# Loading the dense layer's weights over ACT's DMA queue, in three lots, instead of over SP's

## The chip, the core and the metric

The kernel runs on one core of one Trainium2 chip. The metric is the device time of one execution in microseconds (us); the time given for a kernel is the median of its runs. The engines are named as in the profile: PE (TensorE, matmuls), DVE (VectorE), ACT (ScalarE), POOL (GpSimd) and SP (SyncE, which here issues only DMAs). All DMAs of the core are carried out by the same 16 DMA engines, whichever engine issued them.

## The reference

Three layers follow one another. What is computed, cut short:

```python
# 1. gated linear attention: B, H, S, D = 2, 8, 768, 48
f = sigmoid(f_logit)
for t in range(S):
    state = f[:, :, t, :, None] * state + k[:, :, t] (outer) v[:, :, t]
    y[:, :, t] = q[:, :, t] @ state
x = y as 1536 tokens of 384

# 2. dense layer: w_in 384 x 2048, w_out 2048 x 384
h = x @ w_in
x = (h * tanh(log1p(exp(h)))) @ w_out

# 3. eight experts of 384 -> 1024 -> 384, one per token
e = argmax(x @ w_gate);  gate = softmax(x @ w_gate)[e]
out = gate * (relu(x @ w1[e]) @ w2[e])
```

## The kernel before

**Tiling.** The sequence is cut into chunks of 128 tokens: 12 chunks T (6 for each of 2 batches), three of which make a group of 384 tokens. For each chunk the attention takes these steps: `gate` (the logarithm of the forget gate, in five pieces `GATES` that cover 1, 2, 3, 3 and 3 chunks), `pre` (prefix sums of it on PE, exponentials on ACT), `grow` and `mix` (DVE multiplies k and q by these: tiles `kd`, `qd`, `kh`, each from the loaded tile `qkk`), `scores` (PE, then two masks on DVE, lines 765 and 766), `state`, `y` (PE) and `x` (the result, split in a high and a low part, `xT_hi` and `xT_lo`). Every fp32 matmul of the dense layer is made of three over such parts, and its weights are split the same way: ACT copies a slice to `w_in_hi` or `w_out_hi` (lines 578 and 586), DVE subtracts to get `w_in_lo` or `w_out_lo` (lines 840 and 845).

**Order.** The order of work is written out in lists: `prologue_schedule` (chunk 0's gate, prefix sums, and a flag that chooses a path), `first_schedule` (chunks 0 to 2, a second flag, the start of chunk 3), `body_schedule` (the dense layer, 48 steps of `up` and `down`, with the attention chunks 3 to 11 put between them, and the first splits of weights), `tail_schedule`, then the experts. Each of PE, DVE, ACT and POOL walks through the same lists in order, and does its own part of each item. So an engine that waits in one item holds up all its later items. In the body, chunk 4's `pre`, `grow` and `mix` stand at step 1, ahead of `up` 1 and of `gate_weights` (which multiplies `w_gate` into the turned `w_out`, lines 1374 to 1379).

**Loads.** SP issues all plain DMAs in one written order. `load_qkv(T)` loads chunk T's `qkk` and `vt`; from T = 2 on it first waits until DVE has masked the scores of chunk T - 2 (semaphore `s_am`, line 397), and for `vt` until PE has made chunk T - 2's y (line 400). The dense layer's weights stand between these: `w_in` in quarters (`load_w_in`, 768 KB each), `w_out` in halves (`load_w_out`, 1536 KB each), `w_gate_s` (48 KB) and `w_turned` (3072 KB). The order before is: gate piece 0, constants, gate piece 1, qkv 0, gate pieces 2 to 4, qkv 1, **w_in 0**, qkv 2, **w_gate, w_turned, w_in 1**, qkv 3, **w_out 0, w_in 2, w_in 3, w_out 1**, qkv 4, then clearing of buffers in DRAM (`clear`, `zero`) between qkv 5 to 11, and at last the experts' weights. A load is made of one piece for each contiguous run: a quarter of `w_in` 3 x 128 pieces of 2 KB, a half of `w_out` 8 x 128 of 1.5 KB, `w_turned` 3 x 128 of 8 KB, `w_gate` 3 x 128 of 128 B, `qkk` 128 of 5.5 KB, `vt` 128 of 3 KB.

ACT issues no DMA on the path that this data takes.

Of the kernel before, what the change touches and what calls it, by code (L numbers as in the profile page):

```python
# [16 lines left out]
P = 128  # L17
# [9 lines left out]
DM = H * D  # L27
KC = DM // P
# [8 lines left out]
F1 = 2048  # L37
NF1 = F1 // P
# [65 lines left out]

def prologue_schedule():

    return [("gate", 0), ("gate", 1), ("pre", 0), ("total", 0), ("flag", 0), ("mix", 0)]


def first_schedule():  # L110

    out = [("grow", 0)]
    for T in range(TG):
        out.append(("scores", T))
        if T + 1 < TG:
            out += [("pre", T + 1), ("grow", T + 1), ("mix", T + 1)]
        out += [("gate", FIRST + T), ("state", T, 0), ("y", T), ("x", T)]
        if T:
            out.append(("w_in", T - 1))
    return out + [("total", 1), ("flag", 1), ("pre", TG), ("mix", TG), ("state", TG, 0)]  # L120


# [57 lines left out]
def build(nc, f_in, qkk_in, v_in, w_in, w_out, w_out_t, w_gate, w1, w2, consts, out):  # L180
    ctx = ExitStack()
    with ctx:
# [25 lines left out]
        w_gate_s = sb("w_gate_s", [P, KC, EP])  # L208
# [180 lines left out]
        @block.sync  # L389
        def _(sp):  # L390
            def load_f(k):
                a, b = GATES[k]
                sp.dma_start(nl[:, a:b, 0:DM], f_in[:, a:b]).then_inc(s_f[k], 16)

            def load_qkv(T):
                if T >= 2:
                    sp.wait_ge(s_am, T - 1)
                sp.dma_start(qkk[:, T % 2], qkk_in[:, T]).then_inc(s_q[T % 2], 16)
                if T >= 2:
                    sp.wait_ge(s_y, T - 1)  # L400
                sp.dma_start(vt[:, T % 2].rearrange("p h d -> p (h d)"), v_in[:, T]).then_inc(s_v[T % 2], 16)

            def load_expert(e):
                for m, src in enumerate((w1, w2)):
                    if e == 0:
                        sp.wait_ge(s_xt, NT)
                    else:
                        sp.wait_ge(s_lo, 8 * e - 4 * (1 - m))
                    dst = stage[m][:].rearrange("p (c n) -> p c n", c=(KC, NF2)[m])
                    sp.dma_start(dst, src[e].rearrange("(c p) n -> p c n", p=P)).then_inc(s_w[m], 16)  # L410

            def clear(i):
                n = E * SC // INITS
                rows = disp[i * n * P:(i + 1) * n * P, :].rearrange("(c p) n -> p c n", p=P)
                sp.dma_start(rows, far[:].unsqueeze(1).to_broadcast([P, n, ROW])).then_inc(s_init, 16)

            def zero(i):
                n = NT // ZEROS
                rows = out[i * n * P:(i + 1) * n * P, :].rearrange("(c p) n -> p c n", p=P)
                sp.dma_start(rows, far[:, 0:DM].unsqueeze(1).to_broadcast([P, n, DM])).then_inc(s_zero, 16)  # L420

            def load_w_in(i):
                f = slice(i * F1 // 4, (i + 1) * F1 // 4)
                sp.dma_start(w_in_raw[:].rearrange("p (c f) -> p c f", c=KC)[:, :, f],  # L424
                             w_in.rearrange("(c p) f -> p c f", p=P)[:, :, f]).then_inc(s_win[i], 16)

            def load_w_out(i):
                f = slice(i * NF1 // 2, (i + 1) * NF1 // 2)
                sp.dma_start(w_out_raw[:, f, 0:DM], w_out.rearrange("(c p) n -> p c n", p=P)[:, f]
                             ).then_inc(s_wout[i], 16)  # L430

            load_f(0)
            sp.dma_start(cst[:], consts[:, 0:CONST_FIRST]).then_inc(s_cst, 16)
            load_f(1)
            load_qkv(0)
            for k in range(FIRST, len(GATES)):
                load_f(k)
            load_qkv(1)
            load_w_in(0)
            load_qkv(2)  # L440
            sp.dma_start(w_gate_s[:], w_gate.rearrange("(c p) n -> p c n", p=P)).then_inc(s_wg, 16)
            sp.dma_start(w_turned[:], w_out_t.rearrange("(c p) f -> p c f", p=P)).then_inc(s_wt, 16)
            load_w_in(1)
            load_qkv(3)
            load_w_out(0)
            load_w_in(2)
            load_w_in(3)
            load_w_out(1)
            load_qkv(4)
            sp.wait_ge(s_far, 2)  # L450
            clear(0)
            clear(1)
            load_qkv(5)
            clear(2)
            clear(3)
            load_qkv(6)
            zero(0)
            zero(1)
            for T in range(7, NT):
                load_qkv(T)  # L460
            load_expert(0)
            for i in range(2 * TG):
                sp.wait_ge(s_sc[i], 16 * (NG // 2))
            for e in range(E):
                if e:
                    load_expert(e)
                if e >= 2:
                    sp.wait_ge(s_yo, (e - 1) * SC)
                    sp.wait_ge(s_te, (e - 1) * SB)
                    sp.wait_ge(s_te3, e - 1)  # L470
                    sp.wait_ge(s_tk, e - 1)
                sp.dma_start(xs[:, e % 2], disp[e * CAP:(e + 1) * CAP, :].rearrange("(c p) n -> p c n", p=P)
                             ).then_inc(s_xs[e % 2], 16)
            for i in range(2):
                sp.wait_ge(s_out[i], 16 * (E * SC // 2))
# [41 lines left out]

        @block.scalar
        def _(act):
            def gate(k):  # L520
                a, b = GATES[k]
                x = fb[:, k % 2, 0:(b - a) * DM]
                if k < FIRST:
                    act.wait_ge(s_fb, k + 1)
                else:
                    act.wait_ge(s_fbp, k - FIRST + 1)
                nc.scalar.activation(x, x, ACT.Exp, scale=-1.0).then_inc(s_fe, 1)
                act.wait_ge(s_fe, k + 1)
                nc.scalar.activation(x, x, ACT.Ln, bias=1.0).then_inc(s_fn, 1)
# [114 lines left out]

            def run(items, unsafe, base=0):
                for item in items:
                    if item[0] == "gate":
                        gate(item[1])
                    elif item[0] == "pre":
                        pre(item[1])  # L650
                    elif item[0] == "grow" and not unsafe:
                        grow(item[1])
                    elif item[0] == "mix":
                        mix(item[1])
                    elif item[0] == "scores" and unsafe:
                        general(item[1], base)
                    elif item[0] == "x":
                        x(item[1])
                    elif item[0] == "w_in":
                        split_in(item[1])  # L660
                    elif item[0] == "w_out":
                        split_out(item[1])
                    elif item[0] == "up":
                        up(item[1])
                    elif item[0] == "x2_act":
                        g = item[1]
                        T = g * TG + 1
                        act.wait_ge(s_y2, T + 1)
                        if g >= 2:
                            act.wait_ge(s_sc[T % (2 * TG)], 16 * (g // 2))  # L670
                        nc.scalar.copy(xa[:, T % (2 * TG), 0:DM], acc_bank[1][:, 0:DM]).then_inc(s_xa[1], 1)
                        if g < NG - 1:
                            act.wait_ge(s_xa[0], g + 1)
                            act.wait_ge(s_xa[2], g + 1)
                            if g:
                                act.wait_ge(s_dv, 6 * g - 3)
                            nc.scalar.copy(lg[:], acc[:, :, DM:WO]).then_inc(s_lg, 1)
                    elif item[0] == "gate_weights":
                        act.wait_ge(s_wog, 1)
                        nc.scalar.copy(wog[:], b0).then_inc(s_wogs, 1)  # L680
                        act.wait_ge(s_wogt, 1)
                        nc.scalar.activation(over_gate(w_out_s[0]), wog_turned, ACT.Copy).then_inc(s_wogh, 1)
                    elif item[0] == "choice":
                        g = item[1]
                        act.wait_ge(s_dv, 6 * g + 2)
                        nc.scalar.activation(rt[:, 1], rt[:, 0], ACT.Exp).then_inc(s_es, 1)
                    elif item[0] in ("split", "hi"):
                        split(*item[1:])
# [778 lines left out]
```

## Time and profile before

| | us |
|---|---|
| time, median of 3 runs (lowest, highest) | 490.87 (490.02, 491.44) |
| the profiled execution's own time | 491.68 |
| its span in the profile | 489.9 |
| PE busy | 435.0 (89%) |
| DVE busy | 335.5 (68%) |
| ACT busy | 244.3 (50%) |
| POOL busy | 135.6 (28%) |

The span runs from the first to the last instruction of the profiled execution; 1.8 us of its time lie around it. In the chain of work that ended last PE has 76%, DMA 12%, DVE 4% and SP's queue 2%. The page's slices of 12.2 us show PE busy for two to eight tenths in the first five and for nine tenths from the sixth on, up to a gap at about 310 us, between the dense layer and the experts. The DMA engines are busy for nine tenths or more in the slices three to five and less in the second.

### The profile page before, as it was taken

The page shows a single profiled execution, that of the slowest core. Times are in us where ns is not written, and L with a number is a line of the kernel's source. Part 1 is how long each engine was busy: PE and PEld are TensorE (multiplying, and loading weights), DVE is VectorE, ACT ScalarE, POOL GpSimd, SP SyncE. Part 2 cuts the span into 40 slices and gives each one's busy share as a digit, 9 for nine tenths or more (in the row PEclk, how much of TensorE's full clock was granted, in tenths as well). Part 3 has the DMA queues.
Part 4 walks back from the last instruction along what each step waited for, and adds up shares of the span by engine and source line. Part 5 has one row for each costly group of instructions (what it writes and reads, how often), then busy time and mean ns, then how long its engine had stood idle before and what let it go on. Part 6 is the DMA issues. An engine that isn't in the chain of part 4 may idle for free.

```text
span 489.9 us, 8937 instructions
## 1 busy us (share of the span) xinstructions
PE 435.0 (89%) x3440; PEld 405.5 (83%) x3440; DVE 335.5 (68%) x656; ACT 244.3 (50%) x484; POOL 135.6 (28%) x112
## 2 busy tenths in 40 slices
PE   2576789999999999999999999905999999999993
PEld 1354478999989899889999999805999999999993
DVE  1587459797888666786656888652877867867831
ACT  3182347666655546554556667520644553563420
POOL 0520103324323523214433375140022022022112
PEclk9998979999999999999999999965999999999998
DMA  8489966730031230110070010019276667667100
GB/s 294 176 287 388 385 191 216 246 115 19 0 93 58 85 92 1 41 52 19 34 258 0 3 48 1 0 54 340 91 255 217 227 224 240 216 197 274 59 32 28
DMA packets 31477, 68.00 MB, mean 139 GB/s; under 512 B 2612, under 2 KB 22092, under 8 KB 31040
## 3 DMA queue, kind: packets, MB, share of 16 engines
q1 hardware_dynamic: 29120, 62.57, 37.3%
q0 software_dynamic: 2304, 4.74, 2.6%
q8 instruction: 31, 0.51, 0.4%
q14 instruction: 22, 0.18, 0.1%
HBM read 55.47 MB, written 14.19 MB: 142 GB/s over the span
## 4 chain that ended last, share of the span: by engine, by line
PE 76%; DMA 12%; DVE 4%; issue 3%; SPq 2%; ACT 1%; POOL 0%; POOLq 0%; ACTq 0%; DVEq 0%
PE acc L1260 20%; PE bank L1243 19%; DMA xs<-dispatched 7%; PE bank L1305 7%; PE acc L1305 7%; PE bank L1292 4%; PE bankA L1292 4%; PE bankA L1220 3%; DMA qkk<-in_qk 3%; PE bankA L1158 3%; SPq L424 2%; PE bankA L1243 2%; PE bankA L1140 1%; PE acc L1272 1%; DMA nl<-in_f_logit 1%
## 5 line engine op out<-in xcount | busy, mean ns | idle before, releaser
L495 POOL TENSOR_SCALAR mu<-mu 128x384 f32<-128x384 f32 x64 | 79.7, 1246 | 184.8 <-ACT mu L593 184.7
L859 DVE TENSOR_TENSOR g_raw<-mh,ml 128x384 f32<-128x384 f32 x64 | 36.0, 562 | 50.2 <-ACT ml L601 49.8
L1260 PE MATMUL acc<-w_out_hi,g_hi 128*128 128x392 f32 x192 | 65.8, 342 | 0.7 <-DVE g_lo L872 0.5
L1243 PE MATMUL bank<-xT_hi,w_in_hi 128*128 128x384 f32 x177 | 65.2, 368 | 0.5 <-issue 0.4
L949 DVE TENSOR_TENSOR w_lo<-stage,w_hi 128x768 fp32r<-128x768 f32 x64 | 59.7, 954 | 8.6 <-ACT w_hi L610 8.6
L1260 PE MATMUL acc<-w_out_hi,g_lo 128*128 128x392 f32 x192 | 65.3, 340 | 0.0
L1260 PE MATMUL acc<-w_out_lo,g_hi 128*128 128x392 f32 x192 | 65.3, 340 | 0.0
L514 POOL DMA_INDIRECT out<-xa,tok x24 | 28.5, 1188 | 128.6 <-DVE xa L980 112.4
L1243 PE MATMUL bank<-xT_lo,w_in_hi 128*128 128x384 f32 x177 | 60.1, 339 | 0.0
L1243 PE MATMUL bank<-xT_hi,w_in_lo 128*128 128x384 f32 x177 | 60.0, 339 | 0.0
L603 ACT ACTIVATE g_hi<-g_raw 128x384 fp32r<-128x384 f32 x64 | 33.6, 525 | 47.5 <-DVE g_raw L859 47.5
L593 ACT ACTIVATE mu<-bank 128x384 f32<-128x384 f32 x59 | 28.9, 489 | 51.9 <-PE bank L1243 51.9
L610 ACT ACTIVATE w_hi<-stage 128x768 fp32r<-128x768 f32 x64 | 50.3, 835 | 0.0
L615 ACT ACTIVATE hs_hi<-bank 128x256 fp32r<-128x256 f32 x32 | 12.3, 384 | 74.7 <-PE bank L1292 74.7
L1243 PEld LDWEIGHTS bank<-xT_hi,w_in_hi 128*128 128x128 f32 x177 | 33.6, 190 | 5.7 <-issue 2.2
L863 DVE SCALAR_TENSOR_TENSOR mu<-mu 128x384 f32<-128x384 f32 x64 | 35.4, 553 | 3.7 <-POOL mu L495 3.4
L1260 PEld LDWEIGHTS acc<-w_out_hi,g_hi 128*128 128x128 f32 x192 | 36.1, 188 | 1.6 <-DVE g_lo L872 1.0
L1260 PEld LDWEIGHTS acc<-w_out_hi,g_lo 128*128 128x128 f32 x192 | 36.0, 188 | 0.0
L1260 PEld LDWEIGHTS acc<-w_out_lo,g_hi 128*128 128x128 f32 x192 | 36.0, 188 | 0.0
L872 DVE TENSOR_TENSOR g_lo<-g_raw,g_hi 128x384 fp32r<-128x384 f32 x64 | 35.1, 549 | 0.6 <-ACT g_hi L603 0.6
L601 ACT ACTIVATE ml<-ml 128x384 f32<-128x384 f32 x64 | 33.6, 525 | 2.0
L1243 PEld LDWEIGHTS bank<-xT_lo,w_in_hi 128*128 128x128 f32 x177 | 33.7, 191 | 1.1
(164 smaller groups left out, 1045.9 us busy)
## 6 DMA issues: line engine op xcount, KB each, us to landing
stage<-in_moe_w SPq DMA_DIRECT2D x16, 1536.0 KB, 7.7
qkk<-in_qk SPq DMA_DIRECT2D x12, 704.0 KB, 4.6
dispatched<-far SPq DMA_DIRECT2D x4, 1158.0 KB, 11.3
xs<-dispatched SPq DMA_DIRECT2D x8, 579.0 KB, 7.7
vt<-in_v SPq DMA_DIRECT2D x12, 384.0 KB, 4.1
w_in_raw<-in_moe_w_in SPq DMA_DIRECT2D x4, 768.0 KB, 12.9
w_turned<-in_moe_w_out_turned SPq DMA_DIRECT2D x1, 3072.0 KB, 12.8
w_out_raw<-in_moe_w_out SPq DMA_DIRECT2D x2, 1536.0 KB, 15.0
```

The costliest lines, as they stand in the source:

```text
L495: nc.gpsimd.tensor_scalar(mu[:, n % 2], mu[:, n % 2], E20, None, ALU.min).then_inc(s_um, 1)
L601: nc.scalar.activation(ml[:, n % 2], ml[:, n % 2], ACT.Exp, scale=-1.0).then_inc(s_mr, 1)
L603: nc.scalar.activation(gT[0][:, n % GR], g_raw[:, n % GR], ACT.Copy).then_inc(s_gh, 1)
L610: nc.scalar.activation(wts[e % 2][m][0][:, part], stage[m][:, part], ACT.Copy).then_inc(s_hi, 1)
L859: vec.tensor_tensor(g_raw[:, (n - 1) % GR], mh[:, (n - 1) % 2], ml[:, (n - 1) % 2], ALU.mult).then_inc(s_g, 1)
L863: vec.scalar_tensor_tensor(mu[:, n % 2], mu[:, n % 2], 2.0, mu[:, n % 2], ALU.add, ALU.mult).then_inc(s_n, 1)
L872: vec.tensor_tensor(gT[1][:, slot_], g_raw[:, slot_], gT[0][:, slot_].bitcast(FP32), ALU.subtract).then_inc(s_gl, 1)
L949: vec.tensor_tensor(lo[:, part], stage[m][:, part], hi[:, part].bitcast(FP32), ALU.subtract).then_inc(s_lo, 1)
L1243: last = mm(mlp_bank(n)[:, 0:GN], w[a][:, c, f * P:(f + 1) * P], xT[g % 2][b][:, c], start=(c == 0 and a == b), stop=(c == KC - 1 and a == 1))
L1260: last = mm(acc_bank[j][:, 0:WO], gT[a][:, n % GR, j * P:(j + 1) * P], w[b][:, f], start=(f == 0 and a == b), stop=(f == NF1 - 1 and a == 1))
L1292: last = mm(up_bank[f % 4][:, 0:c1 - c0], w[a][:, kc, (f % NF2) * P:(f % NF2 + 1) * P], xe[b][:, e % 2, kc, c0:c1], start=(kc == 0 and a = ...
L1305: last = mm([b5, b2][n % 2][:, 0:DM], hs[a][:, f, c * P:(c + 1) * P], w[b][:, f], start=(f == 0 and a == b), stop=(f == NF2 - 1 and a == 1))
```

## The change

The weight loads leave SP's list. ACT issues the same eight DMAs in three lots, which are new items in the written order: lot 0 in the prologue, behind `gate` 1; lot 1 behind chunk 0's `x`; lot 2 behind chunk 1's `x` and the first split of `w_in`. Only ACT does something for an item `weights`. SP keeps the loads of the gates, constants, q, k and v, the clearing, and the experts' loads, in their old order. No wait is added or taken away, and the data and semaphores of each DMA are the same.

```diff
 def prologue_schedule():
-    return [("gate", 0), ("gate", 1), ("pre", 0), ("total", 0), ("flag", 0), ("mix", 0)]
+    return [("gate", 0), ("gate", 1), ("weights", 0), ("pre", 0), ("total", 0), ("flag", 0), ("mix", 0)]

 def first_schedule():
...
         if T:
             out.append(("w_in", T - 1))
+        if T < 2:
+            out.append(("weights", T + 1))

 # SP
             load_qkv(1)
-            load_w_in(0)
             load_qkv(2)
-            sp.dma_start(w_gate_s[:], ...)
-            sp.dma_start(w_turned[:], ...)
-            load_w_in(1)
             load_qkv(3)
-            load_w_out(0)
-            load_w_in(2)
-            load_w_in(3)
-            load_w_out(1)
             load_qkv(4)

 # ACT
+            def load_weights(part):
+                if part == 0:
+                    load_w_in(0)
+                    act.dma_start(w_gate_s[:], w_gate.rearrange("(c p) n -> p c n", p=P)).then_inc(s_wg, 16)
+                    act.dma_start(w_turned[:], w_out_t.rearrange("(c p) f -> p c f", p=P)).then_inc(s_wt, 16)
+                elif part == 1:
+                    load_w_in(1)
+                    load_w_out(0)
+                else:
+                    load_w_in(2)
+                    load_w_in(3)
+                    load_w_out(1)
...
-                    if item[0] == "gate":
+                    if item[0] == "weights":
+                        load_weights(item[1])
+                    elif item[0] == "gate":
                         gate(item[1])
```

`load_w_in` and `load_w_out` are the functions of before with `act.dma_start` in place of `sp.dma_start`.

## Rows read from the trace of the kernel before

**Rows 1.** Chain of waits, 15 to 62 us: start, us, what held it.
```profile
34.80 7.72 SPq L424
...
42.56 1.46 SPq L424
...
44.06 1.38 SPq L429
...
45.49 14.47 DMA qkk<-in_qk
```

**Rows 2.** Timeline of DVE: start, duration, line, operation, tiles, [idle before <- releaser].
```profile
25.31 0.69 DVE L756 TENSOR_TENSOR kd<-kd,qkk 128x512 f32<-128x512 f32 x1 [1.88 <-ACT kd L549]
...
39.06 1.35 DVE L731 SCALAR_TENSOR_TENSOR nl<-nl,fb 128x1152 f32<-128x1152 f32 x1
...
59.98 0.69 DVE L756 TENSOR_TENSOR kd<-kd,qkk 128x512 f32<-128x512 f32 x1 [3.68 <-DMA qkk<-in_qk]
...
65.48 0.96 DVE L845 TENSOR_TENSOR w_out_lo<-w_out_raw,w_out_hi 128x768 fp32r<-128x768 f32 x1 [0.44 <-ACT w_out_hi L586]
66.53 0.69 DVE L765 TENSOR_TENSOR at<-bankA,cst 128x512 f32<-128x512 f32 x1
67.14 0.68 DVE L766 TENSOR_TENSOR at<-bankA,cst 128x512 f32<-128x512 f32 x1
```

**Rows 3.** Timeline of PE.
```profile
42.39 0.83 PE L1111 MATMUL acc<-nl,cst 128*32 128x384 f32 x8
...
63.29 1.12 PE L1379 MATMUL acc<-cst,wog 128*128 128x128 f32 x4 [4.67 <-ACT wog L680]
```

**Rows 4.** Stretches A:B: length, busy time of each engine, PEclk, DMA share, GB/s.
```profile
18.50:24.50 6.00, 4.47 (x33) 3.89 (x34) 2.67 (x5) 0.45 (x1) 0.00 (x0) 1.00 0.07 13
30.00:64.00 34.00, 21.35 (x292) 15.31 (x291) 23.11 (x37) 14.69 (x27) 5.25 (x3) 0.93 1.03 379
...
64.00:69.00 5.00, 5.00 (x26) 4.45 (x26) 2.54 (x4) 1.01 (x2) 0.00 (x0) 0.50 0.37 107
70.00:130.00 60.00, 59.99 (x532) 55.28 (x525) 50.17 (x88) 42.19 (x86) 19.60 (x15) 1.00 0.40 132
```

**Rows 5.** Chain of waits, 55 to 92 us.
```profile
64.41 2.01 PE bankA L1158 x16
66.42 3.18 PE bank L1243 x9
69.60 1.70 PE bankA L1220 x56
...
80.72 1.56 PE bank L1243 x9
...
83.88 1.09 PE bankA L1158 x16
```

**Rows 6.** Timeline of ACT.
```profile
16.55 0.60 ACT L549 ACTIVATE kd<-bank 128x512 f32<-128x512 f32 x1 [3.42 <-DVE flag L744]
...
29.48 0.60 ACT L536 ACTIVATE qd<-bank 128x512 f32<-128x512 f32 x1 [0.86 <-PE bank L1140]
...
35.06 1.15 ACT L527 ACTIVATE fb<-fb 128x1152 f32<-128x1152 f32 x1
36.25 1.16 ACT L529 ACTIVATE fb<-fb 128x1152 f32<-128x1152 f32 x1
```

**Rows 7.** Timeline of SP: start and duration of each DMA issue.
```profile
6.72 1.81 SPq L401 DMA_DIRECT2D vt<-in_v  x1
8.57 0.44 SPq L424 DMA_DIRECT2D w_in_raw<-in_moe_w_in  x1
...
27.74 0.77 SPq L441 DMA_DIRECT2D w_gate_s<-in_moe_w_gate  x1
...
34.32 0.44 SPq L429 DMA_DIRECT2D w_out_raw<-in_moe_w_out  x1
```

**Rows 8.** DMAs issued from 5.6 to 8.5 us: count, KB each, us to landing.
```profile
qkk<-in_qk SPq DMA_DIRECT2D x1, 704.0 KB, 11.4
```

More of the change, by code:

```diff
@@ L420, in zero @@
                 sp.dma_start(rows, far[:, 0:DM].unsqueeze(1).to_broadcast([P, n, DM])).then_inc(s_zero, 16)
[L422 to L430, printed above, removed]
             load_f(0)
@@ L438, in _ @@
             load_qkv(1)
-            load_w_in(0)
             load_qkv(2)
-            sp.dma_start(w_gate_s[:], w_gate.rearrange("(c p) n -> p c n", p=P)).then_inc(s_wg, 16)
-            sp.dma_start(w_turned[:], w_out_t.rearrange("(c p) f -> p c f", p=P)).then_inc(s_wt, 16)
-            load_w_in(1)
             load_qkv(3)
-            load_w_out(0)
-            load_w_in(2)
-            load_w_in(3)
-            load_w_out(1)
             load_qkv(4)
@@ L519, in _, with load_w_in, load_w_out @@
         def _(act):
+            def load_w_in(i):
+                f = slice(i * F1 // 4, (i + 1) * F1 // 4)
+                act.dma_start(w_in_raw[:].rearrange("p (c f) -> p c f", c=KC)[:, :, f],
+                             w_in.rearrange("(c p) f -> p c f", p=P)[:, :, f]).then_inc(s_win[i], 16)
+            def load_w_out(i):
+                f = slice(i * NF1 // 2, (i + 1) * NF1 // 2)
+                act.dma_start(w_out_raw[:, f, 0:DM], w_out.rearrange("(c p) n -> p c n", p=P)[:, f]
+                             ).then_inc(s_wout[i], 16)
+            def load_weights(part):
[10 more added lines that the diff above has]
+                    load_w_out(1)
             def gate(k):
```

## The prediction

> **What bounds the kernel now.** I read the page's slices first, then the chain of waits of the opening, then the timelines of the engines that it names. From 70 us on PE is busy without a gap for as long as the dense layer lasts (59.99 of 60 us) [rows 4], so a microsecond won ahead of that point reaches the end, and one won on another engine behind it does not. Ahead of it the chain goes through DMA issue. SP stands in `w_in` 2, `w_in` 3 and `w_out` 1 for 7.72, 1.46 and 1.38 us; only at 45.49 does it come to chunk 4's `qkk`, which lands 14.47 us later [rows 1]. SP's own wait for this load (mask of chunk 2 done) was over soon after 39 us: the mask ends just as the next DVE operation begins, at 39.06 [rows 2]. DVE sits idle for 3.68 us until that tile is there, at 59.98 [rows 2]; PE, behind DVE and ACT, is idle for 4.67 us [rows 3]. A second price follows on PE: the granted clock of 64 to 69 us is 0.50, the lower level, behind this idle time, and 1.00 again from 70 [rows 4]. The same 9 matmuls of an `up` step take 3.18 us there and 1.56 later, the 16 of `scores` 2.01 and 1.09 [rows 5].
>
> **SP's side of the change.** Eight DMAs go from its queue. Chunk 4's `qkk` is then issued at about 39.2 instead of 45.49. How late can it land? Between 30 and 64 us the DMA engines move 379 GB/s [rows 4], and the change adds no bandwidth. But from 18.5 to 24.5 they move 13 GB/s [rows 4], because SP waits for chunk 0's mask with `w_turned` behind it. Lot 0, issued at about 10, puts `w_turned` (3.15 million bytes, 8.3 us at 379 GB/s) into that hole. So even if chunk 4's tile had to wait its turn behind the same bytes as before, it would land at 59.96 - 8.3 = 51.7. Its DVE operation could begin at 59.98 - 3.68 = 56.30. The load is in time by 4.6 us at the worst, and by about 10 if SP's queue gets a share of its own. The DVE wait of 3.68 goes whole.
>
> **What is late next.** Everything from `kd` of chunk 4 moves up by 3.68: `wog`, PE's four transposes (63.29 to 59.61). PE's idle ahead of them shrinks from 4.67 to 1.0, so I take it that the clock stays at the upper level. The transposes take 1.12 [rows 3]; at the ratio of `scores` (1.09 / 2.01) they would take 0.61 if all ran at the lower clock, and as the clock fell around them I take 0.8, a gain of 0.3 (bounds 0 and 0.5). `scores` gain 0.92, `up` 2 gains 1.62 [rows 5]. Then PE meets a new wait, for the masks of chunk 3: DVE's `w_out_lo` moves only by 3.68 + 0.3, from 65.48 to 61.50, ends at 62.46, and the two masks behind it take from 66.53 to 67.82, 1.29 us [rows 2], so until 63.84 with the gap between. PE is through `up` 2 at 59.61 + 0.8 + 1.09 + 1.56 = 63.06 and waits 0.78. The chunk's y starts at 63.84 and not at 69.60 [rows 5]. Sum: 3.68 + 0.3 + 0.92 + 1.62 - 0.78 = 5.7 us. Behind it PE has no idle time to lose the gain to.
>
> **ACT's side.** No row shows a DMA issued by ACT. The nearest are SP's: 0.44 for a quarter of `w_in` and for a half of `w_out`, 0.77 for `w_gate` [rows 7], and, when its queue is backed up, 1.4 to 7.7 each [rows 1]. I take the free ones, with 0.44 for `w_turned` too, which has as many pieces as `w_in`.
> Lot 0: 1.65 us behind `gate` 1. ACT's next operations only have to be done by the flag, and ACT is idle for 3.42 us ahead of 16.55 [rows 6]. Cost nothing; without the cover 1.65.
> Lot 1: 0.88 behind chunk 0's x. ACT is idle for 0.86 ahead of 29.48 [rows 6]: at most 0.1, nothing taken.
> Lot 2: 1.3 us ahead of ACT's gate 4 pair, which runs from 35.06 to 37.41 [rows 6] and would end at 38.7. DVE takes its result up at 39.06 and has done at 40.41 [rows 2]; PE reads that from 42.39 [rows 3]. So 0.35 us are left before DVE feels the lot and 2.0 more before PE does: the lot may last 3.7 us for nothing. What waits behind ACT is DVE's gate 4, its state of chunk 2, then PE's totals.
> Does ACT's queue back up as SP's did? SP was held at 34.80 with `w_turned`, `w_in` 1, qkv 3 and `w_out` 0 ahead, by the code 2048 pieces less the part of `w_turned` already moved; and at 6.72, for 1.81 us [rows 7], with 2048 pieces issued and the first three loads' 512 moved or nearly. It was not held at 34.32 with at most some 1,000. I estimate that holding starts near 1,500 pieces. Lot 1 is 1408 pieces, issued by 29.6. Until lot 2's last DMA at 36.2 the engines move 6.6 x 0.379 = 2.5 MB, of which SP's qkv 3 takes 1.1; the remaining 1.4 are `w_in` 1 and 0.4 of `w_out` 0. Left are 0.6 x 1024, and 768 of lot 2: about 1,380. Bounds: no hold, or the hold of SP's rows, 10.6 for the lot.
>
> The sum against the profiled execution is 491.68 - 5.7 = 486.0. That execution was 0.8 above the median; on the median's scale it is 490.87 - 5.7 = 485.2.
>
> **Rivals.**
> *ACT's queue backs up (the other side).* Lot 2 then lasts up to 7.72 + 1.46 + 1.38 = 10.6 us [rows 1]. It takes 3.7 for nothing, so PE's totals come 6.9 late, and PE is idle long enough to lose its clock once more, which rows 5 price at 0.92 + 1.62. 490.87 - 5.7 + 6.9 + 2.5 = 494.6. The change stops being a gain where the lot lasts 9.4 us (3.7 + 5.7), or some 7 with the clock. For it: four issues of SP were held in this very stretch. Against it: two thirds of the bytes that stood ahead of SP there (`w_turned`, qkv 3) are gone or in the other queue. 7 in 100.
> *A short hold.* Lot 2 lasts 5 to 7 us: 1.3 to 3.3 lost, 486.5 to 488.5. 10 in 100.
> *The clock does not come back.* The idle of 1.0 and the wait of 0.78 keep PE at the lower level, or it falls elsewhere: the gain is 3.7 to 4, 487. 9 in 100.
> *Chunk 1's tiles get late.* Lot 0 adds 3.98 MB beside qkv 1, which landed at 5.70 + 11.4 = 17.1 [rows 8]. If all of lot 0 went first it would land 10.5 later, at 27.6, and DVE wants it at 25.31 [rows 2]: 2.3 lost, 487.5. With even shares it is there by 20. 5 in 100. By the Trainium skill ("DMA: Bandwidth & Descriptors", section "Queues, rings and completion order") each DMA engine takes turns between the queues that have work, which speaks for the even shares; no row here has two such queues in use, and the sum would be as it is.
> *The transfer is hidden anyway, nothing gained.* The DMA engines are full from 30 to 64, so a load that is issued earlier could land no earlier, and other loads would be late in its place: 490.9. Against it stands the hole at 18.5 and the 4.6 us to spare. 7 in 100. This is what the Trainium skill says ("DMA: Bandwidth & Descriptors", section "Issuing engines are not separate DMA queues"): issuing from several engines saves only the sequencer's time, "usually small". By that rule the time would be 490.9. The rows agree on the shared bandwidth but not on small: SP's time in issues here is 10.6 us.
>
> **How the numbers follow.** The forecast has 62 in 100: 485.2, with the bounds of its terms 484.2 (no new mask wait, 0.5 for the transposes) to 486.4. A measurement of this kernel can tell about 0.3%, 1.5 us, from no change. Faster: the forecast, the short hold, the clock and chunk 1's tiles, 86, less 2 for their ends: 84. Same: the hidden transfer and small mixtures, 9. Slower: 7. The range 483.9 to 488.7 leaves out the slow end of the short hold and the last two cases.
>
> **What would show it.** In the profile after: chunk 4's `qkk` issued near 39 and no DVE wait for DMA near 56; DMA busy between 18 and 27; the clock near 60 to 70 us at 1.00; ACT's eight issues at 0.4 to 0.8 us each; PE's y of chunk 3 starting near 63.8. The prediction is wrong if an issue on ACT in lot 2 takes over 3 us, if DVE waits for `qkk` at 25 or 56, or if the clock falls at 60.

## The result and the profile after

The changed kernel takes 486.00 us, the median of 6 runs (484.56 to 487.36); the kernel before takes 490.85 (6 runs, 488.95 to 492.26). The ratio of the runs is 0.9908, with a 95% interval of 0.9888 to 0.9928: by the ratio 4.5 us faster (3.5 to 5.5); the two medians lie 4.85 apart. A second set of 4 runs on another occasion (after_again) gave 484.81 us and a ratio of 0.9913 (0.9891 to 0.9936). The forecast was 485.2 us, a gain of 5.7. The profiled executions, 491.68 and 486.32, are 5.4 apart.

The chain of waits of the kernel after, which answers to [rows 1] and [rows 5]; the lines of the code have moved by 8 to 10:

```profile
38.97 3.21 PE acc L1230 x56
42.19 1.28 PE acc L1121 x8
...
56.57 0.68 DVE kd L766
57.25 0.91 DVE qd L759
...
60.18 0.66 PE acc L1389 x4
60.84 1.09 PE bankA L1168 x16
61.93 1.77 PE bank L1253 x9
63.70 0.59 issue
64.28 1.76 PE bankA L1230 x56
```

The 14.47 us of `DMA qkk<-in_qk` are gone from it. Chunk 4's `kd` starts at 56.57 instead of 59.98, and its neighbours follow; `scores` take 1.09 us (2.01 before), `up` 2 1.77 (3.18 before), and y of chunk 3 starts at 64.28 instead of 69.60. Those 5.3 us are nearly the whole difference of the spans, 489.9 and 484.5.

Stretches of the kernel after, in the columns of [rows 4]:

```profile
18.50:24.50 6.00, 4.58 (x34) 3.68 (x34) 2.56 (x4) 0.58 (x3) 0.49 (x1) 0.57 1.02 423
30.00:64.00 34.00, 24.74 (x313) 17.67 (x308) 25.26 (x40) 15.43 (x27) 4.96 (x3) 0.90 0.79 293
...
64.00:69.00 5.00, 4.71 (x73) 4.55 (x74) 3.46 (x7) 3.91 (x9) 1.75 (x2) 1.00 0.73 186
70.00:130.00 60.00, 59.99 (x494) 55.34 (x491) 50.45 (x89) 40.80 (x82) 18.21 (x14) 1.00 0.35 115
```

From 18.5 to 24.5 us the DMA engines move 423 GB/s where they moved 13, and from 30 to 64 they have time to spare (293 and not 379 GB/s). The granted clock from 64 to 69 us is 1.00 where it was 0.50. PE is as full as before from 70 on. In the slices of the page of before the DMA engines are at eight tenths in the third slice and at nine only in the fourth and fifth, and PE is at nine tenths from the seventh slice on, not the sixth.

ACT's timeline around lot 2, its own operations and its DMA issues (ACTq), to be read with [rows 6]:

```profile
33.49 0.48 ACT L578 CAST xT_hi<-acc 128x384 fp32r<-128x384 f32 x1 [0.90 <-PE acc L1230]
33.50 0.42 ACTq L506 DMA_DIRECT2D w_in_raw<-in_moe_w_in  x1
33.87 0.85 ACT L586 ACTIVATE w_in_hi<-w_in_raw 128x768 fp32r<-128x768 f32 x1
33.95 0.51 ACTq L506 DMA_DIRECT2D w_in_raw<-in_moe_w_in  x1
34.49 0.51 ACTq L511 DMA_DIRECT2D w_out_raw<-in_moe_w_out  x1
35.05 1.16 ACT L535 ACTIVATE fb<-fb 128x1152 f32<-128x1152 f32 x1 [0.33 <-issue]
36.24 1.16 ACT L537 ACTIVATE fb<-fb 128x1152 f32<-128x1152 f32 x1
```

The three issues stretch over 1.5 us, but they begin while ACT still runs the operations written ahead of them. ACT's own idle time between those and the gate pair is 0.33 us.

And the load of chunk 4's tiles, issued at 38.64 by SP:

```profile
qkk<-in_qk SPq DMA_DIRECT2D x1, 704.0 KB, 6.8
```

It lands at 45.4, 11 us ahead of its use, with ACT's queue full beside it.

### The profile page after: what moved, and what is told of

It reads as the page before. It is cut to its first block, busy times and chain, and to the rows that moved or that the text cites. A ratio compares the mean times of both kernels' runs of the same rounds, so it can differ in the third digit from the quotient of the medians.

```text
span 484.5 us, 8937 instructions
## 1 busy us (share of the span) xinstructions
PE 432.3 (89%) x3440; PEld 403.7 (83%) x3440; DVE 335.9 (69%) x656; ACT 244.6 (50%) x484; POOL 136.3 (28%) x112
## 4 chain that ended last, share of the span: by engine, by line
PE 80%; DMA 7%; DVE 5%; issue 4%; ACT 1%; POOL 1%; POOLq 0%; SPq 0%; ACTq 0%; DVEq 0%
PE acc L1270 21%; PE bank L1253 20%; PE bank L1315 7%; PE acc L1315 7%; DMA xs<-dispatched 6%; PE bank L1302 5%; PE bankA L1302 5%; PE bankA L1230 3%; PE bankA L1168 2%; PE bankA L1150 2%; PE bankA L1253 2%; PE bankA L1152 1%; PE acc L1282 1%; DMA nl<-in_f_logit 1%; PE bank L1204 1%
## 5 line engine op out<-in xcount | busy, mean ns | idle before, releaser
L878 DVE TENSOR_TENSOR mh<-bank,mu 128x384 f32<-128x384 f32 x59 | 32.9, 557 | 2.0
## 6 DMA issues: line engine op xcount, KB each, us to landing
w_turned<-in_moe_w_out_turned ACTq DMA_DIRECT2D x1, 3072.0 KB, 17.7
```

## The experiments

The change does two things at once: it gives the weights a queue of their own, and it moves `w_turned` into a stretch in which the DMA engines did nothing. The worst case of the prediction, one queue and the moved bytes, says that the second alone would do; the rival is that the queue does it. The first two kernels take each alone. All ratios are to the kernel before, run beside each experiment.

**Only the free stretch (e1_hole_only).** SP issues everything, as before, with two loads moved up:

```diff
             load_w_in(0)
+            sp.dma_start(w_gate_s[:], ...)
+            sp.dma_start(w_turned[:], ...)
             load_qkv(2)
-            sp.dma_start(w_gate_s[:], ...)
-            sp.dma_start(w_turned[:], ...)
             load_w_in(1)
```

> The kernel before, with one change in SP's list: w_gate and w_turned stand ahead of qkv 2 (behind w_in 0) instead of behind it. No DMA is issued by ACT. So w_turned is moved in the stretch in which the DMA engines had nothing to do, but all loads still share SP's one queue. Theory (the free DMA time alone is enough): SP is no longer held for long at w_in 2, chunk 4's qkk is issued near 41 and lands by 52.5, ahead of 56.5 where DVE wants it; DVE's wait of 3.68 us is gone, the clock stays up from 60 us on; 485 to 487 us, as with the change. Rival (a queue of its own for q, k and v is what it takes): qkk still lands after 57 and the time is 489 to 491.

Measured: 485.52 us (4 runs), ratio 0.9905 (0.9868 to 0.9942), as fast as with the change within what these runs resolve. SP's timeline, the DMA's time to landing, and chunk 4's `kd`, which shows no idle time ahead of it:

```profile
34.80 1.74 SPq L424 DMA_DIRECT2D w_in_raw<-in_moe_w_in  x2
36.59 1.33 SPq L429 DMA_DIRECT2D w_out_raw<-in_moe_w_out  x1
39.11 4.42 SPq L398 DMA_DIRECT2D qkk<-in_qk  x1
...
qkk<-in_qk SPq DMA_DIRECT2D x1, 704.0 KB, 14.1
...
56.72 0.69 DVE L756 TENSOR_TENSOR kd<-kd,qkk 128x512 f32<-128x512 f32 x1
```

The three weight loads that held SP for 10.6 us hold it for 3.1. The tile still stands behind all of them, and is held at 39.11 too, but lands at 53.2: late beside the changed kernel's 45.4, and early enough for DVE, which wants it near 56.5. No wait of DVE for `qkk` is left in this trace. So moving the bytes is sufficient for the gain. The second queue adds nothing that these runs can tell; the interval of four runs leaves room for 1.8 us either way.

**Only the second queue (e2_queue_only).**

```diff
 # ACT, part == 0
                     load_w_in(0)
-                    act.dma_start(w_gate_s[:], ...)
-                    act.dma_start(w_turned[:], ...)
 # SP
             load_qkv(2)
+            sp.dma_start(w_gate_s[:], ...)
+            sp.dma_start(w_turned[:], ...)
             load_qkv(3)
```

> The changed kernel, with w_gate and w_turned given back to SP at their old place behind qkv 2; the other weights stay with ACT. So there are two queues, but the free stretch of 18 to 24 us stays unused. If two queues alone are enough: chunk 4's qkk is issued near 39 and, sharing the DMA engines with ACT's queue, lands by 50; 485.5 to 488 us, where a hold of ACT in lot 2 may last some us (its queue drains more slowly beside w_turned) and up to 3.7 us of it cost nothing. If the free DMA time is what counts: qkk lands at 57 or later, behind the same bytes as before, DVE waits for it, and the time is 489.5 to 491.

Measured: 492.71 us (10 runs), ratio 1.0047 (1.0029 to 1.0065): slower than before, outside both expectations. The profiled execution, 489.85 us, is the fastest of the ten, so its rows show a mechanism and not the full size. ACT's timeline, and PE's longest wait behind it:

```profile
33.28 1.70 ACTq L508 DMA_DIRECT2D w_in_raw<-in_moe_w_in  x1
35.01 6.27 ACTq L513 DMA_DIRECT2D w_out_raw<-in_moe_w_out  x1
41.33 1.16 ACT L535 ACTIVATE fb<-fb 128x1152 f32<-128x1152 f32 x1 [7.28 <-issue]
...
PE acc L1121 <- DVE nl L741: 3.6, 1, 3.6
...
qkk<-in_qk SPq DMA_DIRECT2D x1, 704.0 KB, 11.8
```

Chunk 4's tile is in time here too: issued at 38.06, 11.8 us to landing, so 49.9. But ACT is held in the third issue of lot 2 for 6.27 us. Lot 2 lasts from 32.84 to 41.28, 8.4 us; the prediction gave it 3.7 for nothing, which leaves 4.7, of which PE shows 3.6. This is the prediction's rival of the other side, brought about by leaving `w_turned` in the busy stretch. It accounts for the loss of the gain: y of chunk 3 starts at 67.68 here, 3.4 us behind the changed kernel. It does not account for a time above that of before, since in this trace that y is 1.9 us ahead of before's 69.60; what the other nine executions lose beyond it no trace shows.

**A fuller ACT queue (e3_turned_late).**

```diff
                 if part == 0:
                     load_w_in(0)
-                    act.dma_start(w_gate_s[:], ...)
-                    act.dma_start(w_turned[:], ...)
                 elif part == 1:
+                    act.dma_start(w_gate_s[:], ...)
+                    act.dma_start(w_turned[:], ...)
                     load_w_in(1)
```

> The changed kernel, with w_gate and w_turned in lot 1 instead of lot 0: ACT's queue is given 2176 pieces in lot 1 and 1792 more in lot 2. Theory (ACT is held, as SP was, when some 1,500 pieces are outstanding): w_in 2 in lot 2 is held until w_turned has gone, the lot lasts 8 to 10 us instead of 1.5, ACT's gate 4 and all that hangs on it come late; of the hold 3.7 us are free and PE loses its clock once more; 491 to 495 us, slower than before. Rival (ACT's queue holds nobody, a DMA issue on ACT costs 0.5 us whatever is outstanding): 486 to 487 us, or 489 to 491 if only the unused DMA time counts.

Measured: 497.75 us (4 runs), ratio 1.0169 (1.0107 to 1.0231). The direction is that of the theory, the size is beyond it:

```profile
32.74 8.17 ACTq L506 DMA_DIRECT2D w_in_raw<-in_moe_w_in  x1
40.95 2.70 ACTq L506 DMA_DIRECT2D w_in_raw<-in_moe_w_in  x1
43.68 3.75 ACTq L511 DMA_DIRECT2D w_out_raw<-in_moe_w_out  x1
...
PE acc L1121 <- DVE nl L741: 10.0, 1, 10.0
```

The lot lasts 14.7 us, not 8 to 10, as each later issue is held again; that SP's loads and clearing take DMA time beside it is likely, but was not tried apart. 14.7 - 3.7 = 11.0 stands against the 10.0 that PE waits.

**All eight loads in lot 0 (e4_all_at_once).**

```diff
                 if part == 0:
                     ...
-                elif part == 1:
                     load_w_in(1)
                     load_w_out(0)
-                else:
                     load_w_in(2)
                     load_w_in(3)
                     load_w_out(1)
 # first_schedule
-        if T < 2:
-            out.append(("weights", T + 1))
```

> The changed kernel, with all eight weight loads in lot 0, none later: 4352 pieces issued by ACT from 9.4 us on. Theory (held near 1,500 pieces): ACT stands in the issues until w_turned and w_in 1 are through, to about 30 us, before it can make chunk 0's exponentials; its kd of chunk 0 comes near 31 instead of 16; 500 to 508 us. Rival (no hold on ACT): about 486 us.

Measured: one run, 500.22 us. ACT's longest issues and PE's wait for chunk 0:

```profile
12.79 3.40 ACTq L509 DMA_DIRECT2D w_out_raw<-in_moe_w_out  x1
16.22 11.10 ACTq L504 DMA_DIRECT2D w_in_raw<-in_moe_w_in  x2
27.36 1.47 ACTq L509 DMA_DIRECT2D w_out_raw<-in_moe_w_out  x1
...
PE bankA L1164 <- DVE kd L762: 17.7, 1, 17.7
```

As expected, so far as one run can tell. ACT stands in DMA issues until 28.8 us, PE waits 17.7 instead of 4.8 to 5 for chunk 0's `kd`. The two quarters of `w_in` are held longest, with 2,560 pieces issued ahead of them.

**What the clock is worth (e5_busy_wait, e8_busy_wait_short).** The kernel before, with needless matmuls while PE waits; 8 of them in the first kernel, 4 in the second:

```diff
+            def fill(bank, n):
+                for _ in range(n):
+                    mm(bank[:, 0:DM], c_("after"), nl[:, 0, 0:DM], start=True, stop=True)
...
                         last.then_inc(s_wog, 1)
+                        fill(b2, 8)
                         pe.wait_ge(s_wogs, 1)
```

> The kernel before, with 8 needless 128x384 matmuls into a free bank put between w_gate's product and the wait for wog, so PE is busy for about 3.8 of the 4.67 us in which it waited ahead of 63.29. DVE's wait for chunk 4's qkk stays. Theory (the lower clock of 62 to 69 us follows from that idle time, and is worth 0.3 + 0.92 + 1.62 less a new mask wait of 0.75): granted clock 1.00 from 62 to 69, chunk 3's y starts near 67.5 instead of 69.6; 488.5 to 489.2 us, a ratio near 0.996. Rival (the clock falls there for another reason, or the extra matmuls do not count as work): the clock stays at 0.5 and the time at 490.9.

Measured: 489.31 us (10 runs), ratio 0.9986 (0.9969 to 1.0004): by itself inconclusive. In the trace the granted clock from 64 to 69 us is 1.00 and y of chunk 3 starts at 67.62, as the theory had it. But the fills took 5.43 us, not 3.8, and left 0.37 of PE's wait, so in an execution whose tile lands earlier they would hold PE up; that was not seen in a trace. So they were halved:

> As e5_busy_wait, with 4 needless matmuls (2.7 us) instead of 8 (5.4), so they cannot hold PE up where qkk lands earlier. Theory (the clock is worth about 2 us of the change's gain where the wait is long enough to lose it): 487.8 to 489 us, ratio 0.995 to 0.998, y of chunk 3 two us earlier than without. Rival (the clock is worth nothing on the median): ratio 0.999 to 1.001.

Measured: 488.10 us (12 runs), ratio 0.9954 (0.9935 to 0.9974), by the ratio 2.3 us (1.3 to 3.2). Its chain of waits, its stretch behind the wait, and DVE's wait:

```profile
59.96 0.04 DVE kd L756
...
63.27 0.66 PE acc L1384 x4
63.93 1.09 PE bankA L1158 x16
65.02 1.77 PE bank L1247 x9
...
67.37 1.76 PE bankA L1220 x56
```
```profile
64.00:69.00 5.00, 4.41 (x81) 3.87 (x81) 3.13 (x6) 2.49 (x6) 1.17 (x1) 1.00 0.60 174
...
DVE kd L756 <- DMA qkk<-in_qk: 3.6, 1, 3.6
```

The tile comes as late as ever (`kd` at 59.96, and 59.98 before), DVE waits 3.6 us for it, and yet y of chunk 3 starts at 67.37 instead of 69.60. That is the clock alone, since the wait for the load is unchanged: 2.2 us in the trace, less the mask wait that comes in at once. PE's granted clock stays at 1.00 where it fell to 0.50.

**Was the first profile of before a usual one (e7_before_look).** The kernel before once more, without an edit.

> The kernel before, unchanged, profiled a second time. All theories: DVE waits for chunk 4's qkk near 56 to 60 us again. Theory (the sum was made against an execution that lay 0.8 to 2 us above the usual): the wait for qkk, or an earlier step of the opening, is 1 to 2 us shorter here, and the granted clock from 64 to 69 us may be nearer 1. Rival (the forecast's excess over the measured gain is in the changed kernel alone): the opening looks as in the first profile, within 0.3 us.

Measured: 491.33 us, again above the median. From its chain of waits and its stretches:

```profile
44.75 15.17 DMA qkk<-in_qk
...
64.37 2.01 PE bankA L1158 x16
66.38 3.08 PE bank L1243 x9
69.46 1.69 PE bankA L1220 x56
```

The part that the sum was made of looks as in the first profile: `kd` starts at 59.94, DVE waits 3.98 us for it, `scores` take 2.01 and y starts 0.14 us earlier; SP gets to the load 0.7 us sooner, but it lands at the same time. That speaks for the rival, but does not settle it, as both profiles caught the same kind of execution. The mean granted clock is on record for 48 executions of the kernel before that ran beside the experiments. 32 of them have 0.951 to 0.956, with a median of 490.0 us; 13 have 0.964 to 0.966, with a median of 491.2; three lie between. Both profiled executions (0.965) are like the 13. Within each of the three sets of runs these are the longer ones too, by 0.2, 1.9 and 0.7 us. No profile of the unedited kernel before shows the commoner kind, so what differs in it is open.

The traces of other kernels of this study show two things that vary by themselves. In e2, e3 and e5 the second piece of the gates lands about 2 us earlier than in before (DVE waits 5.3 to 5.4 us for pieces 0 and 1, and 7.5 in before), but chunk 0's `kd` only starts 1.0 to 1.2 us earlier. And from PE's last `down` step of the dense layer to the end, work that the change does not touch, before and after take 175.8 and 175.7 us, a second trace of the unedited changed kernel (after_again) 174.3. Neither was tried by an experiment.

**The lower clock that is left (e6_busy_opening, e9_busy_opening_short).** The changed kernel's first chain above has chunk 2's y at 3.21 us, chunk 3's at 1.76, and the granted clock from 39 to 42 us is 0.50: the opening runs in part at the lower clock. For chunk 0's scores the clock column is no guide: it reads 1.00 from 18.5 to 24.5 us before and 0.57 after, and the scores take 2.08 us in both. Here the durations have to tell. The same fills are put in PE's idle time, 7, 3 and 3, and then 3, 1 and 2 of them:

```diff
                     elif item[0] == "scores":
+                        if item[1] == 0:
+                            pe.wait_ge(s_mx, 1)
+                            fill(b0, 7)
                         scores(item[1])
+                        if item[1] == 2:
+                            sums_read(2, False)
+                            fill(b0, 3)
                     elif item[0] == "state":
                         state(*item[1:])
+                        if item[1] == 2:
+                            fill(b0, 3)
```

> The changed kernel, with 13 needless 128x384 matmuls in PE's idle stretches of the opening: 7 ahead of chunk 0's scores (about 16 to 19.5 us), 3 behind chunk 2's scores and 3 behind its state. Theory (the low clock at 20 to 24 and 39 to 44 us follows from PE's idle time, and PE is on the chain there): chunk 0's scores take 1.1 instead of 2.08 us, chunk 2's y 1.8 instead of 3.21; 481.5 to 484 us. Rival (the chain of the opening runs through DVE and ACT, so that PE's faster matmuls win under 1 us, or the fills get in the way): 485.5 to 487 us.

Measured: 485.78 us (9 runs), ratio 0.9923 (0.9899 to 0.9947), no faster than the change. Chunk 0's scores took 1.09 us instead of 2.08, but the fills ahead of them were on the chain themselves:

```profile
16.41 6.47 PE acc L1236 x14
22.88 1.09 PE bankA L1168 x16
```

Chunk 0's scores start at 22.88 instead of 19.92.

> As e6_busy_opening, with 3, 1 and 2 needless matmuls instead of 7, 3 and 3, which took 6.5, 2.1 and 2.1 us and held chunk 0's scores up by 3 us. Theory (the lower clock in the opening costs the chain up to 1.5 us at 39 to 44 and up to 1 at 20 to 24): 482.5 to 484.5 us, ratio to before 0.985 to 0.990. Rival (what PE wins there is lost again to DVE and ACT): 485 to 486, as the changed kernel.

Measured: 482.23 us (5 runs), ratio 0.9824 (0.9799 to 0.9849), by the ratio 8.6 us faster than before and the fastest kernel of the study. The chain of waits and one stretch:

```profile
19.16 1.18 PE bankA L1168 x16
...
21.68 8.84 DMA qkk<-in_qk
...
37.52 1.79 PE acc L1230 x55
```
```profile
39.00:42.00 3.00, 2.03 (x43) 0.90 (x34) 2.94 (x6) 1.22 (x2) 0.00 (x0) 1.00 1.06 396
```

Chunk 0's scores take 1.18 us instead of 2.08, chunk 2's y 1.79 instead of 3.21. So PE's matmuls are on the chain of the opening, and what they win is not all lost to DVE and ACT; which of the three fills wins how much was not tried. Two waits turn up in turn. DVE asks for chunk 2's `qkk` before it has landed and is idle for 1.85 us: SP issues it at 21.68, while `w_turned` is on its way, and the chain has its 8.84 us. And ACT's lot 2, issued 2.6 us earlier than in the changed kernel, is held:

```profile
31.32 2.48 ACTq L506 DMA_DIRECT2D w_in_raw<-in_moe_w_in  x1
33.83 1.41 ACTq L511 DMA_DIRECT2D w_out_raw<-in_moe_w_out  x1
```

That makes 4.4 us for the lot instead of 1.5. The changed kernel itself feels neither of the two, but it is not far from them.

## Why the prediction came out as it did

**The wait goes (forecast 3.68).** Right in kind: no wait for `qkk` is left. `kd` moved by 3.41, not 3.68, because the opening ahead of it had lost a little: `kd` stands at 56.57 and not 56.30. The changed kernel was 0.5 us ahead at 39 us (chunk 2's masks end at 38.61, and at 39.15 before) and had lost that by 45, where DVE's next reduction, behind PE, starts at 45.03 and not at 44.78; PE's totals behind y take 1.28 us where [rows 3] have 0.83. The profile shows the lower clock from 39 to 42 us in both, and over more of the following stretch in the changed one.

**Where the load would land.** The worst case was 51.7, in one queue; e1, which is that case, shows 53.2. The changed kernel's 45.4 shows that the tile does not wait for all of ACT's queue. Both are ahead of 56.5, which is why the two kernels tie. Chunk 1's `qkk`, for which a rival feared, landed 13.2 us after its issue at 5.92, at 19.1; no DVE wait for it is left at 25.

**The clock comes back (0.3 + 0.92 + 1.62).** Measured 0.46, 0.92 and 1.41. The term for the transposes was set too low, that for `up` 2 too high, since it was compared with a step of 1.56 us while this one takes 1.77 at the full clock. e8 shows the term by itself at 2.2, the forecast's 2.84 less its new wait giving 2.06.

**The new wait of PE for chunk 3's masks (0.78).** 0.59, at the place named. The profile gives it no releaser ("issue"), but the end of the second mask does: here and in e1, e2, e5, e8 and e9 this y starts 0.21 to 0.22 us after it.

```profile
63.39 0.68 DVE L776 TENSOR_TENSOR at<-bankA,cst 128x512 f32<-128x512 f32 x1
```

One step in the sum was missing: DVE's `qd` took 0.99 us and not 0.69, which cost 0.3 between `kd` and `wog` (3.61 us from `kd` to the transposes, and 3.31 before).

The sum as measured in the traces: from PE's transposes on, 3.11 (63.29 to 60.18) + 0.46 + 0.92 + 1.41 - 0.59 = 5.31, against 5.7. The runs give 4.5, with an interval of 3.5 to 5.5, so the forecast's 5.7 lies 1.2 above its middle and just outside it. The traces account for 0.4 of that. For the rest there is a likely reason and no shown one: the sum was made on an execution of the less common kind, with a median of 491.2 us and not 490.0 (e7 above). In the second trace of the changed kernel y of chunk 3 starts at 64.08, 5.5 us ahead of the first profile of before, so the terms hold in a second trace; its span is 482.9 us, 1.6 shorter than the first one's, and 1.4 of that lie in the experts' part, where the kernel is the same in both. The upper bound of 486.4 does not follow from the bounds that the prediction names: with nothing for the transposes the sum gives 485.4.

**ACT's side.** The costs of nothing were right; the issues run beside ACT's own operations, which the prediction had not counted on. Lot 2 took 1.5 us with no hold, as the count of about 1,380 pieces had it. The count is an estimate with a thin margin: the same lot was held in e9, and in e4 the fourth issue, with 1,152 pieces issued ahead of its own 384, took 2.07 us.

**The rivals.** "ACT's queue backs up" is a real mechanism, shown by e2, e3 and e4 wherever `w_turned` or more loads stand in front of lot 2, and by e9, where lot 2 comes earlier. Its hold of 10.6 us had been taken as the upper bound; e3 has 14.7, so the bound was too low. "Hidden anyway" was wrong here, and so was "the clock does not come back": 1.00 from 60 to 69 us, with PE idle for 1.21 and 0.59. On the Trainium skill's statement ("DMA: Bandwidth & Descriptors", section "Issuing engines are not separate DMA queues") that issuing from several engines saves only the sequencer's time, the runs agree more than the forecast let on: the second queue alone gains nothing (e2) and the gain comes without it (e1). Its "usually small" did not hold here for a queue that was backed up, where the issuing engine lost 10.6 us before and up to 14.7 in e3.

## What to carry to other kernels

Look for stretches in which the DMA engines are idle because the queue's next entry waits for a semaphore, and put large loads that wait for nothing in front of that entry; here that gave the same gain with and without a second queue, as far as the runs can tell. A DMA issued from a compute engine is free only while its queue is short: count the pieces outstanding, keep the lots small, and name what stands behind them. A wait on the way to TensorE can cost more than its own length: behind one of 4.67 us the lower clock took 2.2 us more. Matmuls that nobody needs, fitted well inside the idle time, got that part back. And profile a kernel of which executions differ more than once, and look whether the profiled one is of the common kind, before a forecast rests on it.

## What was not expected of the hardware

- DMA issues on ACT ran beside its own operations: in lot 2 the first began 0.01 us after the cast written ahead of it had begun, and 1.5 us of issues left ACT idle for 0.33.
- A backed-up queue cost the engine that issues much more than the issue: 6.27 us for one DMA that takes 0.5 free (e2), 14.7 for three (e3), 11.10 for two (e4).
- With another queue full beside it, SP's 704 KB tile landed 6.8 us after its issue, and 14.1 us after it behind the same weights in one queue (e1).
- 4 fp32 matmuls of 384 columns (2.85 us) in a wait of 4.67 us kept the granted clock at 1.00 and gave 2.2 us in the next three steps (e8).
